# TensorE takes the down tiles of a unit in two blocks between the up products

### Which function is being tuned?

```python
def _moe_ref(x, w_gate, w1, w2):          # x 2304x512, w1 8x512x1024, w2 8x1024x512
...
    out = np.zeros((N, D), dtype=np.float32)
    for e in range(E):
        h = np.maximum(x @ w1[e], 0.0)
        ye = h @ w2[e]
        out += P[:, e:e + 1] * ye
    return out.astype(np.float32)

def _moe2_ref(x, w_in, w_out):            # w_in 512x2048, w_out 2048x512
    h = x @ w_in
    g = np.maximum(0.01 * h, h)
    return (g @ w_out).astype(np.float32)
```

### Which lines change?

TensorE's order in a unit was A11, S1, tile 0, A12, S2, tile 1, S4, S3, tile 2, A22, tile 3 (and tile 4 with u = 0). It becomes A11, S1, A12, S2, tiles 0 and 1, S4, S3, tiles 2 and 3 (and 4), A22. VectorE's operations in a unit are put into an order that goes with it, in the experts' units and in the feed-forward ones. The operations themselves stay as they are.

```diff
--- before.py
+++ after.py
@@ -1101,30 +1101,28 @@
                     if isinstance(k, int) and k == 0:
                         first_lows(first, ends)
 
-                firsts(0, 2)
+                firsts(0, 3)
+                lows(k, 2)
+                sum_11(k, u)
+                gating(k, 0)
+                low(k, u, 1, 0, 0, b_b)
                 tile(0)
-                gating(k, 0)
-                sum_11(k, u)
-                firsts(2, 3)
-                lows(k, 2)
+                turn_x2(k, 0)
+                firsts(3, 5)
                 tile(1)
-                turn_x2(k, 0)
-                low(k, u, 1, 0, 0, b_b)
                 sum_22(k, u)
                 sum_12(k, u)
-                firsts(3, 5)
+                lows(k, 0)
+                firsts(5, 7)
+                low(k, u, 2, 1, 1, b_c[1 - u])
                 tile(2)
-                lows(k, 0)
-                low(k, u, 2, 1, 1, b_c[1 - u])
                 low(k, u, 3, 1, 0, b_c[u])
-                firsts(5, 6)
-                low(k, u, 4, 0, 1, b_a[u])
-                firsts(6, 7)
+                turn_x2(k, 1)
                 tile(3)
-                turn_x2(k, 1)
                 if u == 0:
                     tile(4)
                 lows(k, 1)
+                low(k, u, 4, 0, 1, b_a[u])
                 gating(k, 3)
 
             def leaky_unit(k, u, prev):
@@ -1137,28 +1135,28 @@
                     dve.wait_ge(leak_done, g0 + n)
                     d.tensor_tensor(of[:, 0:NU[u]], of[:, 0:NU[u]], leak[:, 0:NU[u]], ALU.max).then_inc(g_done, 1)
 
+                lows(k, 2)
+                sum_11(k, u)
                 result(n, s, t0, g, how, e)
-                sum_11(k, u)
-                lows(k, 2)
+                leaky(1, b_b, t1)
+                turn_x2(k, 0)
+                plain_low(k, u, 1, 0, 0, b_b)
                 result(n, s, t0 + 1, g, how, e)
-                turn_x2(k, 0)
-                leaky(1, b_b, t1)
                 sum_22(k, u)
                 sum_12(k, u)
-                plain_low(k, u, 1, 0, 0, b_b)
-                result(n, s, t0 + 2, g, how, e)
                 lows(k, 0)
                 leaky(2, b_c[1 - u], t5)
                 leaky(3, b_c[u], u2)
+                result(n, s, t0 + 2, g, how, e)
                 plain_low(k, u, 2, 1, 1, b_c[1 - u])
                 plain_low(k, u, 3, 1, 0, b_c[u])
+                turn_x2(k, 1)
                 result(n, s, t0 + 3, g, how, e)
-                turn_x2(k, 1)
-                leaky(4, b_a[u], t1)
                 if u == 0:
                     result(n, s, t0 + 4, g, how, e)
+                lows(k, 1)
+                leaky(4, b_a[u], t1)
                 plain_low(k, u, 4, 0, 1, b_a[u])
-                lows(k, 1)
 
             def kind(n):
 
@@ -1431,7 +1429,6 @@
                 if isinstance(k, int) and k == 0:
                     pe.wait_ge(o_done, ITERS)
                     last_logits(0)
-                tile(0)
                 operand_ready(k, 2)
                 product(b_b, u, s, A12, B21, True).then_inc(b_done, 1)
                 pe.wait_ge(t1_copied, k + 1)
@@ -1442,6 +1439,7 @@
                 if isinstance(k, int) and k == 0:
                     last_logit_tiles(0)
                     last_logits(1)
+                tile(0)
                 tile(1)
                 pe.wait_ge(t5_copied, k + 1)
                 operand_ready(k, 4)
@@ -1452,12 +1450,12 @@
                 if isinstance(k, int) and k == 0:
                     last_logit_tiles(1).then_inc(lg_done, 1)
                 tile(2)
+                tile(3)
+                if u == 0:
+                    tile(4)
                 pe.wait_ge(c22_done, k + 1)
                 operand_ready(k, 6)
                 product(a_bank, u, s, A22, T4, False).then_inc(a_done, 1)
-                tile(3)
-                if u == 0:
-                    tile(4)
 
             def granule(n):
                 unit(2 * n, 0, n % 2, (n - 1, (n - 1) % 2) if n else None)
```

### What does the profiler show before the change?

The page is one execution under the profiler, slowest core; times in us unless marked ns, Lnnn a source line. Parts: engine busy times, 40 slices in busy tenths (PEclk is TensorE's granted clock), DMA queues, the critical chain, the costliest instruction groups (busy, mean ns, idle before and its releaser), DMA issues.

```text
span 2020.3 us, 36540 instructions
## 1 busy us (share of the span) xinstructions
PE 2006.4 (99%) x12576; PEld 1791.2 (89%) x12576; DVE 1199.8 (59%) x2764; ACT 624.1 (31%) x1678; POOL 1169.8 (58%) x1453
## 2 busy tenths in 40 slices
PE   8999999999999999999999999999999999999999
PEld 6788899999999999998999999899999989999998
DVE  8977856555555555566455555545555576667666
ACT  8962232222222222232222222222222243334332
POOL 4435555555556665575555666565555576667550
PEclk9999999999999999999999999999999999999999
DMA  5411111111111111115211111111111115111211
GB/s 182 130 47 52 43 43 52 42 42 42 42 51 42 52 42 42 42 44 123 65 52 42 42 42 42 52 42 50 43 42 42 42 48 133 54 50 60 72 42 48
DMA packets 79891, 113.81 MB, mean 56 GB/s; under 512 B 44352, under 2 KB 53056, under 8 KB 79808
## 3 DMA queue, kind: packets, MB, share of 16 engines
q1 hardware_dynamic: 79808, 112.76, 18.5%
HBM read 103.30 MB, written 9.44 MB: 56 GB/s over the span
## 4 chain that ended last, share of the span: by engine, by line
PE 93%; DVE 5%; issue 1%; ACT 0%; POOL 0%; DVEq 0%; ACTq 0%; POOLq 0%
PE bank L1405 16%; PE bank L1406 16%; PE bank L1407 16%; PE bank L1324 15%; PE bank L1321 15%; PE bank L1323 14%; DVE sc L847 1%; DVE sc L832 1%; PE bank L1278 0%; ACT sc L609 0%; DVE einv L843 0%; DVE esum_eps L841 0%; PE bank L1248 0%; DVE acc L931 0%; DVE row_sum L951 0%
## 5 line engine op out<-in xcount | busy, mean ns | idle before, releaser
L942 DVE SCALAR_TENSOR_TENSOR acc<-bank,gate,acc 128x512 f32<-128x512 f32 x495 | 371.6, 751 | 569.2 <-PE bank L1407 569.2
L1324 PE MATMUL bank<-x_hi,up_lo 128*128 128x256 f32 (+1 forms) x2240 | 663.0, 296 | 0.0
L1323 PE MATMUL bank<-x_lo,up_hi 128*128 128x256 f32 (+1 forms) x2240 | 662.4, 296 | 0.0
L1321 PE MATMUL bank<-x_hi,up_hi 128*128 128x256 f32 (+1 forms) x2240 | 661.0, 295 | 0.5 <-DVE hs_lo L1071 0.2
L1406 PE MATMUL bank<-down_lo,hs_hi 128*128 128x512 f32 x1440 | 568.0, 394 | 0.0
L1405 PE MATMUL bank<-down_hi,hs_hi 128*128 128x512 f32 x1440 | 567.5, 394 | 0.4 <-DVE hs_lo L1077 0.4
L1407 PE MATMUL bank<-down_hi,hs_lo 128*128 128x512 f32 x1440 | 560.2, 389 | 0.0
L1321 PEld LDWEIGHTS bank<-x_hi,up_hi 128*128 128x128 f32 x2240 | 423.9, 189 | 30.8 <-DVE bank L1055 1.6
L1323 PEld LDWEIGHTS bank<-x_lo,up_hi 128*128 128x128 f32 x2240 | 423.8, 189 | 24.7
L1324 PEld LDWEIGHTS bank<-x_hi,up_lo 128*128 128x128 f32 x2240 | 423.8, 189 | 0.0
L436 POOL TENSOR_TENSOR up_lo<-stage_up,up_hi 128x256 fp32r<-128x256 f32 x546 | 385.5, 743 | 6.3
(11 more groups left out here) (130 smaller groups left out, 1781.2 us busy)
## 6 DMA issues: line engine op xcount, KB each, us to landing
stage_up<-w_up SPq DMA_DIRECT2D x80, 512.0 KB, 3.5
stage_down<-w_down SPq DMA_DIRECT2D x80, 512.0 KB, 3.5
qk<-qk SPq DMA_DIRECT2D x15, 576.0 KB, 3.8
v_nat<-v SPq DMA_DIRECT2D x16, 320.0 KB, 3.0
x_mem<-x_turned SPq DMA_DIRECT2D x72, 64.0 KB, 2.2
xr<-x_mem SPq DMA_DIRECT2D x16, 256.0 KB, 4.5
result<-acc SPq DMA_DIRECT2D x16, 256.0 KB, 2.9
xr<-x_mem SPq DMA_DIRECT2D x4, 128.0 KB, 4.3
```

The costliest lines, as they stand in the source:

```text
L942: last = d.scalar_tensor_tensor(out=to, in0=y[:, :], scalar=share(g, tile, e), in1=to, op0=ALU.mult, op1=ALU.add)
L1321: m.matmul(to[:, 0:n], up_hi[s][:, w], x_hi[u][:, x], start=first and c == 0, stop=False, skip_group_check=True)
L1323: m.matmul(to[:, 0:n], up_hi[s][:, w], x_lo[u][:, x], start=False, stop=False, skip_group_check=True)
L1324: last = m.matmul(to[:, 0:n], up_lo[s][:, w], x_hi[u][:, x], start=False, stop=c == 1, skip_group_check=True)
```

### What were the times without the change?

| | |
|---|---|
| time, median of 3 runs | 2020.21 us (2019.83 to 2020.49) |
| span of the profiled execution (its own time) | 2020.3 us |
| PE (TensorE matmul) busy | 2006.4 us, 99% |
| PEld (weight load, beside the matmuls) busy | 1791.2 us, 89% |
| DVE (VectorE) busy | 1199.8 us, 59% |
| ACT (ScalarE) busy | 624.1 us, 31% |
| POOL (GpSimd) busy | 1169.8 us, 58% |
| chain that ended last | PE 93%, DVE 5%, issue 1% |
| longest sum of PE's waits | 6.3 us in 14 waits, in attention |

### What was expected?

The prediction took TensorE to bound the kernel where the change acts. From 2020.2 us it took 9.6 us for fewer switches into down tiles and added 1.5 us of waits: 2012 us, range 2006 to 2022.

### Faster or slower?

New time over old: 1.0014, so close to no change.

The changed kernel takes 2023.09 us (median; 2022.36 to 2025.18) against 2020.41 us (2019.6 to 2022.21) of the kernel before, 20 runs each: a ratio of 1.0014, 95% interval 1.0007 to 1.002. It is 2.7 us slower, where 8 us less were forecast.

The account below looks back on a forecast made before the run.

Parts of the forecast that it names:

- TensorE bounds the kernel: Between 400 and 900 us TensorE is busy throughout at full clock, VectorE 265 of 500 us; matmuls keep number and shape.
- a block of down tiles costs TensorE about 0.03 us: Each switch into down tiles and out costs 0.03 us; four blocks per unit become two, 9.6 us less over 160 units.
- the allowance of 1.5 us for waits in all: Closer deadlines, with more work ahead of tile 2's result in 16 feed-forward units with u = 0, add 1.5 us.
- the rival that gave 2035 us: VectorE's low part delays tile 2's result 0.4 us in 80 units; TensorE waits 24 us in all; any slower outcome: 0.13.
- tile 4's bank as the closest deadline: With u = 0, tile 2's result frees the bank at 2.45 us into the block; tile 4 is due at 2.75 us.

### Why was the prediction wrong?

**The main cause.** The change made the kernel 2.7 us slower (ratio 1.0014) because the 6.3 us that TensorE gained in its stream were outweighed by waits of 9 us in about a dozen of the 80 granules (passes over 256 hidden columns, two units each), in which VectorE or ScalarE has extra work. With the old order kept in 14 granules, these dozen among them, and the new one in all others, the kernel took 2014.8 us against 2020.3 us, 5.5 us faster. With seven of eight balancing rounds and nearly all of the scaling left out, the changed order took 2018.4 us in place of 2023.1 us, and granules 3 to 7 took 23.52 us like any other.

**That TensorE bounds the kernel and only spacing and waits can move the time** was right. The times of the expert and feed-forward part in the traces, +2.6 us in the changed kernel, match the timed +2.7 us.

**That a block of down tiles costs TensorE about 0.03 us, 9.6 us for two blocks fewer per unit,** was right in kind and half as large again as measured. The granule went from 23.60 to 23.52 us, 0.02 us for each block; one half of the change alone gave 23.56 us. I compared a tile alone (1.39 us) with one behind another tile (1.36 us). The difference is that of slow starts: the first five matmuls of a down block behind an up product start 0.026 us later in all than in the steady stream. But the first matmuls of the up product behind a block start 0.005 to 0.007 us closer together, and that went with the block too. The term was 6.3 us in 79 granules. Of the 10.8 us between the forecast and the measured change, this term makes 3.3 us; the waits make 7.4 us.

**The step that failed is the allowance of 1.5 us for waits in all.** The waits added 8.9 us. I checked deadlines on one ordinary unit, and there they all held: tile 4 never waited for its bank in an ordinary granule, and the rival that gave 2035 us by it (tile 2's result delayed in all 80 units with u = 0) did not come. But I carried this unit over to all 160, though the code shows that some carry more. Against the kernel before, these added 1.4 us in granule 0, where VectorE's new order puts work for the first operands ahead of a sum that the seventh up product waits for; 2.9 us in granules 3 to 5, where VectorE balances the shares; 1.3 us in granules 6 and 7, where ScalarE's copy for the fourth up product stands behind three scalings of 1.94 us together; 0.5 us in granule 8, where results are merged; and 3.0 us in granules 64 and 72, where operands of a new phase are made (0.3 us of small terms brings the sum of 9.1 us to 8.9 us). The forecast named tile 4's bank as the closest deadline; it was missed in granules 8, 32, 64 and 72 and cost 1.8 us. Two others cost more, 4.0 us each: that of tile 2's bank (a wait of 1.1 us in each of granules 3 to 5), and that of the fourth up product (waits of up to 1.2 us), which lost the 1.39 us of tile 0 ahead of it.

**Not seen at all: contention between GpSimd and VectorE.** In granules 3 to 5 a small VectorE operation lands in GpSimd's 1.68 us cast and lasts 1.23 us (before) or 1.53 us (after), where it takes 0.3 us without the cast. It does so in both orders. With the cast cut to 64 columns, these three granules became 1.05 us shorter in all in the kernel before and 3.7 us in the changed one. So the old order had room for all but 0.35 us of the delay in each granule, and the new one passes nearly all of it, 1.25 us, on to TensorE. VectorE's own balancing work alone adds only 0.08 us per granule in the new order.

**The order of VectorE** was a gain in all: with TensorE's new order and VectorE's old one the kernel took 2026.7 us. Its gain stands nearly all in the feed-forward granules, about 0.2 us in most of them; an ordinary granule of the experts took 23.52 us with either, and granule 0 was better with the old one, 17.04 us in place of 18.44 us. The two halves of the change are no independent parts either. Each alone gave half of the spacing gain and made the kernel slower than the whole did: 2025.8 us with only A22 moved behind the tiles, 2024.6 us with only tile 0 moved beside tile 1.

**Left open:** the waits of granules 64 and 72 were taken away only together with all the others, by the old order, so that which load makes them is not shown by a run of its own; what makes the 0.21 us each in granules 66 and 67; and by which mechanism a larger matmul starts slowly behind smaller ones.

### What carries over to other kernels?

When an order gains a little in every pass of a loop, look for the passes that aren't like the others (first, last, phase turns, side work on other engines) before the gain is multiplied: a slack of 1.4 us that is idle in 66 passes may be what others among the remaining 14 live on. Put the new order where the other engines have room and keep the old one elsewhere; that made 2023.1 us into 2014.8 us here. And try the engines' orders one at a time: here VectorE's new order was a gain in the feed-forward passes, of no account in ordinary passes of the experts, and a loss of 1.4 us in the first pass. A VectorE operation several times longer than its twin in the next pass is a sign to look at what GpSimd does in that moment.

### What did the runs show of the hardware?

The steady distance between starts of these matmuls, at a granted clock of 1.00 (2.4 GHz), was 0.120 us for 256 columns, 0.1467 us for 320 and 0.2267 us for 512: the columns at 2.4 GHz and 0.0133 us, the same at each size. In the kernel before, the first five 512-column matmuls behind 256-column ones took 0.027 us more in all and behind 320-column ones 0.025 us more, and the first smaller ones behind them 0.007 us (256 columns) and 0.005 us (320) less: 0.020 us for the block either way. Between 256 and 320 columns (down tiles cut to 320 columns) the distances were 0.1492 and 0.1175 us for one matmul each way, against 0.1467 and 0.120 us, which cancels. Behind a wait the next distance was longer too: 0.34 us in place of 0.23 us in granule 4 of the changed kernel (512 columns).

Two VectorE operations that started inside GpSimd's cast did not run slower by a share but lasted until about the cast's end: in granule 4 of the kernel before the addition ended at 216.81 + 1.23 = 218.04 us and the cast at 216.32 + 1.68 = 218.00 us; in the changed kernel the multiply ended at 220.65 us and the cast at 220.50 us. Two others beside a cast kept their time: the reduction at 216.47 us inside the first of these casts took 0.30 us, and a tile's result, which reads a PSUM bank, took 0.75 us at 1006.38 us beside a cast that began at 1006.29 us and took 1.04 us (kernel before), as it does elsewhere. The Trainium skill, SBUF — State Buffer, section "SBUF: two separate sides", says that the port pair which VectorE and GpSimd share is locked for a whole instruction and the loser fully blocks; the two ends agree with that. It names two-port modes and operations with two SBUF inputs as those of VectorE that take part. The multiply has two such inputs; the addition with a constant has one, and so would be of the first kind, which no run here tells.
